# Attention and two MLPs: VectorE adds the causal mask while it takes the row maximum

### What is the reference?

```python
# attention: B, H, S, D = 4, 8, 576, 64
scores = (1 / sqrt(D)) * q @ k.T
cum = cumsum(maximum(s, 0), axis=-1)
bias = -(cum[:, :, :, None] - cum[:, :, None, :])
scores = where(causal, -1e9, scores + minimum(bias, 0))   # causal: column > row
scores = scores - max(scores, axis=-1)
attn = exp(scores)
attn = attn / (sum(attn, axis=-1) + 1e-9)
x = (attn @ v)                    # as 2304 tokens x 512
# first MLP:  x = ((x @ w1) * (x @ w2)) @ w3 @ w_out
# second MLP: h = x @ w_in; solu = h * softmax(h); layer norm times g_ln; @ w_out
```

### What does the change do?

The mask becomes a float32 tile in SBUF, wide enough that a slice of it covers a whole unit row (zeros, then the triangle). The row maximum becomes one `tensor_tensor_reduce` per head and unit: it adds the mask to the scores in PSUM, writes the negated sum to `prob` in SBUF, and takes the minimum of it, which is the negated maximum. ACT takes the exponential in place in `prob`, with a scale of -1. The mask products go. A score bank is free after the row maximum, and the wait for the transposes of the pair before moves from ACT to VectorE. `k_lo` runs in slot 4, two pairs ahead, in place of the start of the pair, one ahead. VectorE's loop over pairs is written out.

```diff
@@ constants, tiles
+BIG = 3e38
+KLO_SLOT, KLO_AHEAD = 4, 2
-            maskd = sb(ph, "maskd", [P, 2, P], bf16)
-            maskt = sb(ph, "maskt", [P, TAIL], bf16)
+            maskd = sb(ph, "maskd", [P, QT * P + P])
+            maskt = sb(ph, "maskt", [P, S])
...
@@ TensorE, scores
                 if u <= 1:
-                    since(e, exp_done[u + 4], p)
+                    since(e, nmax_ready[u + 4], p)
                 elif u <= 3:
-                    since(e, exp_done[6], p)
+                    since(e, nmax_ready[6], p)
                 elif u <= 5:
-                    e.wait_ge(exp_done[u - 4], p + 1)
+                    e.wait_ge(nmax_ready[u - 4], p + 1)
                 else:
-                    e.wait_ge(exp_done[3], p + 1)
+                    e.wait_ge(nmax_ready[3], p + 1)
...
-                        e.matmul(o, l[0:KB, cols], kl[0:KB, c, 0:w], start=False, stop=False)
-                    n = len(UNITS[u])
-                    diag = ps[:, SBANK[u], 0:n * w].rearrange("p (c n) -> p c n", c=n)[:, :, w - P:w]
-                    mm = e.matmul(diag, identb[:, :], maskd[:, 0:n, :], start=False, stop=True)
+                        mm = e.matmul(o, l[0:KB, cols], kl[0:KB, c, 0:w], start=False, stop=(n == len(UNITS[u]) - 1))
...
-                            mm = e.matmul(o, l[0:KB, cols], kl[0:KB, c, ks], start=False, stop=(c == 1 and h == 0))
-                        if h == 1:
-                            mm = e.matmul(o[:, HALF - TAIL:HALF], identb[:, :], maskt[:, :], start=False, stop=True)
+                            mm = e.matmul(o, l[0:KB, cols], kl[0:KB, c, ks], start=False, stop=(c == 1))
@@ ACT, exps
                 e.wait_ge(nmax_ready[u], p + 1)
-                since(e, trans_done[u], p)
-                if u == NU - 1:
-                    since(e, trans_done[NU], p)
                 for n, (c, t, col) in enumerate(UNITS[u]):
                     s, w = STAT[u] + n, WIDTH[u] // len(UNITS[u])
-                    dst = prob[:, POFF[u] + col:POFF[u] + col + w]
-                    if u < NU - 1:
-                        src = ps[:, SBANK[u], col:col + w]
-                    else:
-                        dst = dst.rearrange("p (h n) -> p h n", h=2)
-                        src = ps[:, SBANK[u]:SBANK[u] + 2, 0:HALF]
-                    ins = e.activation(dst, src, ACT.Exp, bias=nmax[:, s:s + 1], accum_out=rsum[:, par, s:s + 1])
+                    x = prob[:, POFF[u] + col:POFF[u] + col + w]
+                    ins = e.activation(x, x, ACT.Exp, scale=-1.0, bias=nmax[:, s:s + 1], accum_out=rsum[:, par, s:s + 1])
@@ VectorE, row_max
-                s, n = STAT[u], len(UNITS[u])
                 e.wait_ge(scores_ready[u], p + 1)
-                if u < NU - 1:
-                    src = ps[:, SBANK[u], 0:WIDTH[u]].rearrange("p (c n) -> p c n", c=n)
-                    axis = AX.X
-                else:
-                    src, axis = ps[:, SBANK[u]:SBANK[u] + 2, 0:HALF], AX.XY
-                e.tensor_reduce(nmax[:, s:s + n], src, axis, ALU.max, negate=True).then_inc(nmax_ready[u], 1)
+                since(e, trans_done[u], p)
+                if u == NU - 1:
+                    since(e, trans_done[NU], p)
+                for n, (c, t, col) in enumerate(UNITS[u]):
+                    s, w = STAT[u] + n, WIDTH[u] // len(UNITS[u])
+                    x = prob[:, POFF[u] + col:POFF[u] + col + w]
+                    if u < NU - 1:
+                        src, mask = ps[:, SBANK[u], col:col + w], maskd[:, QT * P + P - w:]
+                    else:
+                        src = ps[:, SBANK[u]:SBANK[u] + 2, 0:HALF]
+                        x, mask = (y.rearrange("p (h n) -> p h n", h=2) for y in (x, maskt[:, :]))
+                    ins = e.tensor_tensor_reduce(x, src, mask, -1.0, BIG, ALU.add, ALU.min, nmax[:, s:s + 1])
+                ins.then_inc(nmax_ready[u], 1)
@@ VectorE, pair
-            def pair(p, i, par, before, more):
-                if before and more:
-                    k_lo(p + 1, 1 - par)
+            def pair(p, i, par, before, more, ahead):
...
+                    if u == KLO_SLOT and ahead:
+                        k_lo(p + KLO_AHEAD, par)
...
-            pair(0, 0, 0, False, True)
-            pair(1, 0, 1, True, True)
-            with e.Fori(1, PAIRS // 2 - 1) as i:
-                for par in range(2):
-                    pair(2 * i + par, i, par, True, True)
-            pair(PAIRS - 2, PAIRS // 2 - 1, 0, True, True)
-            pair(PAIRS - 1, PAIRS // 2 - 1, 1, True, False)
+            pair(0, 0, 0, False, True, True)
+            for p in range(1, PAIRS - 1):
+                pair(p, p // 2, p % 2, True, True, p + KLO_AHEAD < PAIRS)
+            pair(PAIRS - 1, PAIRS // 2 - 1, 1, True, False, False)
```

More of the change, by code:

```diff
@@ L378, in _ @@
             step(e.memset(identb[:, :], 0.0))
-            step(e.memset(maskd[:, :, :], 0.0))
+            step(e.memset(maskd[:, :], 0.0))
             step(e.memset(maskt[:, :], 0.0))
@@ L394, in _ @@
                                  base=0, pattern=[[-1, P]], channel_multiplier=1))
-            step(e.affine_select(out=maskd[:, :, :], in_=maskd[:, :, :], compare_op=ALU.is_ge, fill=MASKED,
-                                 base=0, pattern=[[0, 2], [-1, P]], channel_multiplier=1))
+            tri = maskd[:, QT * P:]
+            step(e.affine_select(out=tri, in_=tri, compare_op=ALU.is_ge, fill=MASKED,
+                                 base=0, pattern=[[-1, P]], channel_multiplier=1))
             for c in range(2):
                 settle()
-                step(e.affine_select(out=maskt[64 * c:64 * c + 64, :], in_=maskt[64 * c:64 * c + 64, :],
-                                     compare_op=ALU.is_ge, fill=MASKED, base=0, pattern=[[-1, TAIL]],
-                                     channel_multiplier=1))
+                tri = maskt[64 * c:64 * c + 64, QT * P:]
+                step(e.affine_select(out=tri, in_=tri, compare_op=ALU.is_ge, fill=MASKED, base=0,
+                                     pattern=[[-1, TAIL]], channel_multiplier=1))
             settle()
@@ L671, in mlp1_hidden @@
                 if isinstance(n, int) and n == 0 and f < 2:
-                    e.wait_ge(exp_done[5 + f], PAIRS)
+                    e.wait_ge(nmax_ready[5 + f], PAIRS)
                 for w in range(2):
```

### Where does the old version spend its time?

One profiled execution on the slowest core, in us unless ns is written; L12 is line 12 of the kernel. 1 busy time (PEld: TensorE's weight loads), 2 busy tenths in 40 slices (PEclk: granted clock), 3 DMA queues, 4 the chain that ended last, 5 costly groups with the idle time before them and its releaser, 6 DMA issues.

```text
span 764.7 us, 12846 instructions
## 1 busy us (share of the span) xinstructions
PE 749.3 (98%) x4902; PEld 675.3 (88%) x4902; DVE 391.0 (51%) x622; ACT 284.4 (37%) x639; POOL 182.8 (24%) x177
## 2 busy tenths in 40 slices
PE   9998999999999999999999999999899999999998
PEld 8877888888888999999999999999788888888886
DVE  4875778778774321222212212124885665656653
ACT  3545676676774221222312212224123222322231
POOL 4516766665630270000000000003620000000000
PEclk9998999999999999999999999999999999999999
DMA  8695688676630060000000000000000000000001
GB/s 249 200 251 189 171 218 200 172 185 170 173 106 1 1 220 1 1 1 0 0 0 0 0 0 0 0 1 28 27 1 28 27 14 27 14 27 27 14 27 41
DMA packets 26056, 53.80 MB, mean 70 GB/s; under 512 B 5168, under 2 KB 13360, under 8 KB 26032
## 3 DMA queue, kind: packets, MB, share of 16 engines
q1 hardware_dynamic: 26032, 53.47, 24.9%
HBM read 41.19 MB, written 7.55 MB: 64 GB/s over the span
## 4 chain that ended last, share of the span: by engine, by line
PE 83%; DVE 9%; DMA 3%; SPq 2%; issue 1%; ACT 1%; POOL 1%; DVEq 0%; ACTq 0%; POOLq 0%
PE ps L678 26%; PE ps L795 13%; PE ps L770 12%; PE ps L741 12%; PE ps L603 6%; PE ps L635 4%; DVE kst L1049 2%; PE ps L779 2%; PE ps L572 2%; PE ps L573 2%; DMA w_raw<-w_out 2%; DVE wb_lo L1165 1%; DMA raw<-w 1%; PE ps L583 1%; PE ps L584 1%
## 5 line engine op out<-in xcount | busy, mean ns | idle before, releaser
L678 PE MATMUL ps<-x_hi,wa_hi 128*128 128x384 f32 x384 | 129.4, 337 | 0.8 <-DVE x_lo L1112 0.8
L678 PE MATMUL ps<-x_hi,wa_lo 128*128 128x384 f32 x384 | 129.0, 336 | 0.0
L678 PE MATMUL ps<-x_lo,wa_hi 128*128 128x384 f32 x384 | 128.9, 336 | 0.0
L1117 DVE TENSOR_TENSOR ab<-a_sb,ps 128x384 f32<-128x384 f32 x48 | 26.6, 554 | 194.2 <-ACT a_sb L893 194.2
L860 ACT ACTIVATE prob<-ps,nmax 128x128 f32<-128x128 f32 (+2 forms) x144 | 78.4, 551 | 49.3 <-DVE nmax L1083 49.3
L678 PEld LDWEIGHTS ps<-x_hi,wa_hi 128*128 128x128 f32 x384 | 72.6, 189 | 1.1 <-issue 1.0
L1083 DVE TENSOR_REDUCE nmax<-ps 128x1 f32<-128x384 f32 (+4 forms) x112 | 68.0, 620 | 10.8 <-PE ps L586 4.6
L678 PEld LDWEIGHTS ps<-x_lo,wa_hi 128*128 128x128 f32 x384 | 72.6, 189 | 0.0
L678 PEld LDWEIGHTS ps<-x_hi,wa_lo 128*128 128x128 f32 x384 | 72.5, 189 | 0.0
L893 ACT ACTIVATE a_sb<-ps 128x384 f32<-128x384 f32 x48 | 23.6, 492 | 127.2 <-PE ps L678 127.2
L603 PE MATMUL ps<-ident,prob 128*128 128x128 f32 x384 | 62.7, 286 | 6.4 <-DVE xT L1106 5.1
(11 more groups left out here) (133 smaller groups left out, 1533.7 us busy)
## 6 DMA issues: line engine op xcount, KB each, us to landing
qraw<-qT SPq DMA_DIRECT2D x32, 288.0 KB, 4.3
kraw<-kT SPq DMA_DIRECT2D x32, 288.0 KB, 4.8
kb<-kst SPq DMA_DIRECT2D x16, 288.0 KB
out<-osb SPq DMA_DIRECT2D x18, 256.0 KB, 2.0
vv<-v_main SPq DMA_DIRECT2D x16, 256.0 KB, 4.2
raw<-w SPq DMA_DIRECT2D x8, 512.0 KB, 6.7
w_raw<-w3T SPq DMA_DIRECT2D x7, 512.0 KB, 4.2
w_raw<-w_out SPq DMA_DIRECT2D x8, 256.0 KB, 4.8
```

What stands on the lines that cost most here:

```text
L678: mm = e.matmul(o, x[:, f, ws], y[:, k, :], start=(k == 0 and t == 0), stop=(k == KT - 1 and t == 2))
L1117: e.tensor_tensor(ab[:, f % 2, :], a_sb[:, f % 2, :], ps[:, 2 * (f % 2) + 1, 0:NT], ALU.mult)\
```

### How fast was the old version?

| | before |
|---|---|
| time, median of 3 (us) | 762.29 (762.2 to 764.15) |
| the profiled execution: time, span (us) | 766.46, 764.7 |
| busy in the span: PE, DVE, ACT, POOL | 98%, 51%, 37%, 24% |
| attention loop, 120 to 140 us, busy of 20 us: PE, DVE, ACT, POOL | 19.80, 15.78, 14.69, 14.04 |
| the same, 180 to 200 us | 19.66, 15.98, 13.01, 12.28 |
| chain that ended last, share of the span: PE, DVE | 83%, 9% |

### What did the forecast say?

TensorE and VectorE were taken to bound the attention loop together, at 11.64 us per pair. At 11.3 us, 16 x 0.35 us is 5.5 us off 762, giving 757 us, between 745 and 768 us.

### What happened to the run time?

The edit cost 3.8% of the run time.

The changed kernel takes 792.49 us (median of 4 runs, 789.71 to 793.48) against 762.29 us: a ratio of 1.0384, 95% interval 1.0353 to 1.0415, so about 30 us slower.

What follows compares the result with a forecast made beforehand.

Steps and rivals of the forecast that it cites:

- The step that failed: VectorE, attention loop: `k_lo`, 2.01 us, moves to slot 4 before 1.36 us of idle time, where it is largely free.
- The term of the mask products: TensorE, attention loop: mask products go, 0.43 us per pair on the chain, with some more beside `k_lo` near 0.55 us.
- 11.3 us per pair: Attention loop: VectorE needs about 10.9 us, TensorE about 11.1; waiting for each other, they take 11.3 us per pair.
- The term of the masked maxima: VectorE: nine masked maxima replace seven reductions; two more starts and nine accumulator reads add about 1.1 us per pair.
- The prediction's way to the slower side: Serial read behind each masked maximum: VectorE near 11.9 us per pair, about 767 us; slower by over 0.3%: chance 0.23.
- two engines bound the loop together: Attention loop: TensorE is busy nearly throughout, yet the chain of waits leaves it once per pair for VectorE's `k_lo`.
- 1.6 us of nothing: Start of a pair: `k_lo` holds about 1.6 us of the chain, but removing it uncovers TensorE's own work, not free time.

### Why was the prediction wrong?

**The main cause, stated outright.** The forecast was 757 us, a gain of some 5 us; the changed kernel took 792.49 us, a loss of some 30. `k_lo`, moved in front of the copy of unit 5's transposes, runs there at the same time as GpSimd's subtraction for the low half of q and lasts 3.28 us. TensorE waits 1.84 us per pair for the copy behind it, and in half of the pairs its clock then halves. With `k_lo` alone moved, masks still on TensorE, the kernel took 793.21 us, as slow as the full change (792.49 us). With `k_lo` alone put back at the start of the pair the changed kernel took 762.61 us, no different from the kernel before. With `k_lo` left in slot 4 and GpSimd's subtraction made to wait for it, it took 756.55 us.

**The step that failed.** The prediction moved `k_lo`, at the 2.01 us it had at the start of the pair, in front of 1.36 us of idle time on VectorE and put it there as largely free. Two things were wrong with that.

First, the duration. The 2.01 us was read beside one neighbour and carried to another. `k_lo` ends a constant time after the end of the GpSimd step that was under way when it began, however early it was issued:

| kernel | GpSimd step under way ends at | k_lo starts | k_lo ends | ends later by |
|---|---|---|---|---|
| before (start of pair) | 208.67 | 207.87 | 209.88 | 1.21 |
| after (slot 4) | 214.21 | 212.15 | 215.43 | 1.22 |
| changed, k_lo at start of pair | 216.29 | 215.36 | 217.52 | 1.23 |
| before, k_lo in slot 4 | 202.80 | 200.55 | 204.01 | 1.21 |
| changed, subtraction kept away | none | 209.29 | 210.65 | lasts 1.36 |

(us; each end is start plus duration in its timeline.) The GpSimd steps of the first and the third row are these, of the kernel before and of the changed kernel with `k_lo` put back:

```profile
207.39 1.28 POOL L467 TENSOR_TENSOR wa_lo<-raw,wa_hi 128x512 fp32r<-128x512 f32 x1
...
215.02 1.27 POOL L470 TENSOR_TENSOR wa_lo<-raw,wa_hi 128x512 fp32r<-128x512 f32 x1
```

The same holds for every pair of the five traces: wherever the GpSimd step had more than 0.15 us still to run, `k_lo` ended 1.20 to 1.23 us after it, behind GpSimd's rounding of q as behind its subtractions. So the two do not share a rate: `k_lo` does little (some 0.15 us of its 1.36 us) until GpSimd's step is over and then runs at its own pace. At the start of a pair it met the last 0.8 us of a 1.28 us subtraction for the weights; in slot 4 it met nearly the whole of a 2.37 us one. Then the roles change: GpSimd's next small step, 0.45 us on its own, took 1.56 us because `k_lo` was running. VectorE's masked maximum, which reads one operand from PSUM, shows nothing of this: it took 0.55 to 0.56 us for 384 columns beside GpSimd's subtractions for the weights and for q, and 0.55 us with GpSimd idle. The Trainium skill says this in "SBUF — State Buffer", section "Who interferes with whom": a VectorE instruction with two SBUF inputs contends with a GpSimd instruction that reads SBUF, and issue order decides who blocks; its section "SBUF: two separate sides" calls it an exclusive lock held for the whole instruction. The four ends above agree, to within the 0.15 us by which 1.21 to 1.23 us stays under 1.36 us.

Second, the idle time itself. Even at 2.01 us `k_lo` would have overrun it by 0.65 us, and the prediction put nothing down for that. VectorE's 1.36 us was a wait for TensorE's transposes of unit 5, and the copy behind it is the next thing TensorE asks for. Such a gap is slack only up to the moment at which the other engine arrives. `k_lo` of 1.36 us fits: with the subtraction made to wait, TensorE waited 0.2 us in all for that copy in 85 us. `k_lo` of 3.28 us is 1.92 us longer, and TensorE waited 1.84 us in every pair.

**What the prediction did not have: the clock.** The wait of TensorE is followed, in half of the pairs, by a lower granted clock. Here are three consecutive stretches of the changed kernel, of 1 us each (stretch: us, busy us of PE, PEld, DVE, ACT, POOL, then the granted clock, DMA share, GB/s).

```profile
215.00:216.00 1.00, 0.00 (x0) 0.00 (x0) 0.97 (x2) 0.00 (x0) 1.00 (x2) 1.00 0.00 0
216.00:217.00 1.00, 0.70 (x5) 0.73 (x6) 0.97 (x4) 0.22 (x1) 0.92 (x2) 0.83 0.00 0
217.00:218.00 1.00, 1.00 (x7) 0.67 (x7) 0.61 (x4) 1.00 (x5) 0.69 (x1) 0.50 0.91 221
```

After this stretch with nothing on TensorE the clock goes from 1.00 to 0.50, that is from 2.4 to 1.2 GHz, and is back at 0.97 in 220 to 221 us. Of the twelve pairs from 76.9 to 239.2 us six took 14.3 to 14.4 us, with a clock of 0.50 to 0.56 in 3 us of the work behind the wait; the other six took 12.7 to 12.8 us, with a clock of 1.00. Where the subtraction was made to wait and TensorE did not stand, the clock was 1.00 all through 80 to 220 us. The chain of the changed kernel has the price: sixteen records of the product with v cost 1.02 us in one pair and 1.90 us in the next.

```profile
204.64 1.02 PE ps L633 x16
...
217.91 1.90 PE ps L633 x16
```

From the transposes behind the wait to the next scores the same work takes 2.67 us (203.57 to 206.24) in the one pair and 4.27 us (216.30 to 220.57) in the other. The 1.60 us between them account for the pair of 14.31 us against the one of 12.73 us. The size adds up: 10.78 us without the collision, 1.84 us of wait and 0.8 us (half of 1.60) make 13.4 us, and the twelve pairs measured average 13.52 us. In the two profiled executions the spans differ by 25.7 us; 23.1 us of that lie between the loop's first and last division by the row sums (215.2 us in place of 192.1).

**The term of the mask products, 0.55 us per pair off: TensorE had less to do, but by itself that gained nothing.** With `k_lo` at the start of the pair and no mask products, TensorE was busy 133.14 us of 80 to 220 us in place of 138.08, about 0.4 us per pair less. Yet the pair took 11.62 us, as before (11.64 us), since VectorE sets the pace at the start of a pair and TensorE only waits longer for its division: 4.2 us in 100 us in place of 1.1. With `k_lo` off that path too, and short, the pair took 10.78 us, 0.86 us below the kernel before. So the forecast gain is there with both halves of the change together, and the prediction's 11.3 us per pair was even too cautious; the collision hid it. How much of the 0.86 us the mask products give is not shown: no run kept them with `k_lo` in slot 4 and the subtraction waiting.

**The term of the masked maxima, 1.1 us per pair added: too large.** Two plain reductions of 384 columns took 0.93 us from start to next start where their scores were ready (the kernel before with `k_lo` alone moved, below), two masked ones 0.96 us. In the kernel before the two plain ones took 1.15 us (206.27 to 207.42), but the second started only at 206.95, when TensorE's mask product for it had ended (206.93 on the chain).

```profile
204.66 1.01 DVE L1083 TENSOR_REDUCE nmax<-ps 128x1 f32<-128x384 f32 x2
205.59 0.41 DVE L1089 COPY pT<-ps 128x256 f32<-128x256 f32 x1
```

The accumulator's read is 84 ns (mean) and the next instruction starts with it, so nine reads cost VectorE next to nothing. In the changed kernel with `k_lo` put back VectorE was busy 115.01 us of 80 to 220 us in place of 112.67, 0.2 us per pair more, and most of that is `k_lo` itself at 2.16 us in place of 2.01 us. The prediction's way to the slower side, a serial read behind each maximum, did not happen either. The kernel became slower by another way, which none of its sentences held.

**What was right:** two engines bound the loop together, removing `k_lo` from the start of the pair uncovers TensorE's own work rather than 1.6 us of nothing (with the subtraction made to wait TensorE was busy 139.31 of the 140 us from 80 to 220 us), and both halves of the change together are worth under 1 us per pair.

**What the loop gains and the start loses.** The kernel with the subtraction kept away gains 0.86 us per pair in the loop, which over 16 pairs would be some 14 us, and the whole gains 0.9%, about 6 us. In the profiled executions the loop from its first division to its last takes 179.2 us in place of 192.1, 12.9 us less, but that first division starts at 75.5 us in place of 70.4, so 5.1 us are lost ahead of it. The trace shows where. In the first pair `k_lo` stands in slot 4 too, and there it waits 5.53 us for GpSimd's rounded half of k, which is ready only after GpSimd has split two blocks of weights:

```profile
65.76 2.18 DVE L1041 SCALAR_TENSOR_TENSOR kst<-kraw,kst 64x1152 fp32r<-64x1152 f32 x1 [5.53 <-POOL kst L429]
67.97 0.69 DVE L1090 COPY pT<-ps 128x512 f32<-128x512 f32 x1
```

The copy behind it starts at 67.97 us, in the kernel before at 60.67 us, and from 64 to 68 us TensorE does nothing. In the kernel before this `k_lo` waits too, 3.06 us, but behind that copy. Open: no run put it elsewhere in the first pair, so it is not shown that the 5.1 us come back.

### What carries over to other kernels?

Before moving a step to a gap, look at two things in the trace: what the other engine that reads the same memory (here GpSimd) does in that stretch, and who asks for the instruction behind the gap, and when. A duration holds only for its neighbours: this step took 1.36, 2.01 and 3.28 us with the same operands. One wait that keeps two colliding steps apart can turn a loss into a gain when the engine that is made to wait has time to spare.

### What did the runs show of the hardware?

A VectorE instruction with both operands in SBUF and GpSimd steps from SBUF to SBUF took turns: the later one, `k_lo`, ended 1.20 to 1.23 us after the earlier one, whatever its start, against 1.36 us alone; GpSimd's 0.45 us step grew to 1.56 us the other way round. A masked maximum with accumulator, one operand in PSUM, was about as fast as a plain reduction (0.48 us a step at 384 columns against 0.465 us, start to start). One gap of 1.84 us on TensorE was followed by 3 us at half the clock (217 to 220 us) in one pair, and a gap of 1.85 us in the next pair by none; the runs do not show what tells the two apart.
